# Earlier function loads on ScalarE, an earlier split of the third E tile, and an earlier input split for the second block, in a fused convolution and two-FFN kernel

## What was changed

- A helper `set_table` on ACT applies a function to the one-column tile `warm`. The table load then stands in front of this small instruction. It is called at the head of every E stage after a G stage (Exp), at the head of every G stage after an E stage (Sigmoid, ahead of `take_y`), for the softmax's Exp, and for Sigmoid right after it. A semaphore `table_set` orders the calls.
- In an E stage after a G stage, ACT and DVE make the high and low part of tile 1 ahead of the bend of tile 2 (of `below` and `hidden` on DVE), not behind it.
- In the first G stage, the x split of the second block stands at t = NG-3 = 9 instead of 10, ahead of that tile's `hi_part` and `lo_part`.

```diff
+            def set_table(func, before):
+                wait(act, table_set, before)
+                nc.scalar.activation(warm[:], warm[:], func).then_inc(table_set, 1)
+
             def g_phase(base, n, prev):
+                if prev == "E":
+                    set_table(ACT.Sigmoid, 2 * (n - 2) + 3)
                 for t in range(NG):
...
                     bend(base, t, ACT.Sigmoid, hid[2 * (t % 2)])
                     if prev is None and t + AHEAD < NG:
                         split_g_weights(t + AHEAD)
+                    if prev is None and t == NG - 3:
+                        split_x(1, 0)
+                        split_x(1, 1)
                     hi_part(base, t)
                     if prev == "E" and t == 2:
                         take_z(base, n - 2)
-                    if prev is None and t == NG - 2:
-                        split_x(1, 0)
-                        split_x(1, 1)
...
             def e_phase(base, n, prev, aside=None):
-
+                if prev == "G":
+                    set_table(ACT.Exp, 2 * n + 2)
                 for t in range(NE):
+
+                    early = prev == "G" and t == 2
+                    if early:
+                        hi_part(base, t - 1)
                     bend(base, t, ACT.Exp, hid[t % 4])
-                    if t or prev == "E":
+                    if (t or prev == "E") and not early:
                         hi_part(base, t - 1)
...
-            nc.scalar.activation(warm[:], warm[:], ACT.Exp)
+            set_table(ACT.Exp, 0)
             act.wait_ge(cw_step, 3)
             nc.scalar.activation(taps[:], taps[:], ACT.Exp).then_inc(cw_exped, 1)
+            set_table(ACT.Sigmoid, 1)
...
                     m = 2 * (t - (3 if prev else 2))
                     if 0 <= m < 2 * K:
                         tap(n + 1, m)
+                    if prev is None and t == NG - 3:
+                        split_x(1, 0, xs)
+                        split_x(1, 1, xs)
                     lo_part(base, t)
...
                 for t in range(NE):
+                    early = prev == "G" and t == 2
+                    if early:
+                        lo_part(base, t - 1)
                     dve.wait_ge(curve_done, base + t + 1)
```

More of the change, by code:

```diff
@@ L94, in ffn_kernel @@
         warm_set = sem("warm_set")
+        table_set = sem("table_set")
         cw_exped = sem("cw_exped")
@@ L616, in g_phase @@
                         take_z(n - 2)
-                    if prev is None and t == NG - 2:
-                        split_x(1, 0, xs)
-                        split_x(1, 1, xs)
             def e_phase(base, n, prev, aside=None):
                 for t in range(NE):
+                    early = prev == "G" and t == 2
+                    if early:
+                        lo_part(base, t - 1)
                     dve.wait_ge(curve_done, base + t + 1)
```

## The computation

```python
w = np.exp(w); w = w / (np.sum(w, axis=-1, keepdims=True) + 1e-09)
out = np.einsum('hk,bskhg->bshg', w, x_unf)          # x_unf: 7 shifted windows of x
gate = 1.0 / (1.0 + np.exp(-(x @ w_gate)))
val = x @ w_val
x = (gate * val @ w_out)
h = x @ w_in
g = np.where(h > 0.0, h, alpha * (np.exp(np.minimum(h, 0.0)) - 1.0))
return (g @ w_out)
```

## The kernel as it stood

| | us |
|---|---|
| three runs | 1248.43, 1249.48, 1249.89 (median 1249.48) |
| profiled execution | 1249.72 |
| its span (first to last instruction) | 1247.9 |
| PE matmul busy | 1211.0 (97% of the span) |
| DVE busy | 922.6 (74%) |
| ACT busy | 621.9 (50%) |
| POOL busy | 84.6 (7%) |
| mean granted clock of PE | 0.996 |

### Profiler output for the unedited kernel

The page is one execution under the profiler, slowest core; times in us unless marked ns, Lnnn a source line. Parts: engine busy times, 40 slices in busy tenths (PEclk is TensorE's granted clock), DMA queues, the critical chain, the costliest instruction groups (busy, mean ns, idle before and its releaser), DMA issues.

```text
span 1247.9 us, 27082 instructions
## 1 busy us (share of the span) xinstructions
PE 1211.0 (97%) x10220; PEld 967.6 (78%) x10220; DVE 922.6 (74%) x1503; ACT 621.9 (50%) x1053; POOL 84.6 (7%) x84
## 2 busy tenths in 40 slices
PE   5899999999999999999999999999999999999998
PEld 3797877878788787887878878787887878878776
DVE  7777777777777777777777787777777777777786
ACT  4445545355454544545445454554545545454554
POOL 2540001010010100101001010000101001010000
PEclk9999999999999999999999999999999999999999
DMA  6210100011010110100101001010101101001000
GB/s 196 86 36 19 48 18 21 25 34 29 17 34 16 30 29 17 34 30 17 29 17 35 28 17 29 17 46 17 30 16 34 29 17 34 30 17 29 18 2 26
DMA packets 14342, 39.09 MB, mean 31 GB/s; under 512 B 2288, under 2 KB 2288, under 8 KB 14320
## 3 DMA queue, kind: packets, MB, share of 16 engines
q1 hardware_dynamic: 14176, 38.78, 11.1%
q10 hardware_dynamic: 144, 0.01, 0.0%
HBM read 15.71 MB, written 6.29 MB: 18 GB/s over the span
## 4 chain that ended last, share of the span: by engine, by line
PE 89%; DVE 5%; issue 4%; ACT 1%; DMA 1%; DVEq 0%; ACTq 0%; SPq 0%
PE hid L218 49%; PE z_acc_a L249 13%; PE y_acc_a L249 10%; PE z_acc_b L249 9%; PE y_acc_b L249 6%; DVE below L624 2%; DVE h_split L569 1%; DVE hidden L627 1%; ACT curve L423 1%; PE z_acc_a L261 1%; PE z_acc_b L261 0%; DVE mixed L547 0%; DMA ys<-ys 0%; PE y_acc_a L261 0%; DVE hidden L606 0%
## 5 line engine op out<-in xcount | busy, mean ns | idle before, releaser
L218 PE MATMUL hid<-xs,gw 64*128 64x512 f32 x3240 | 622.2, 393 | 4.0 <-issue 4.0
L218 PEld LDWEIGHTS hid<-xs,gw 64*128 64x128 f32 x3240 | 487.3, 185 | 76.6 <-issue 4.4
L218 PE MATMUL hid<-ys,ew 64*128 64x512 f32 x2160 | 483.2, 393 | 0.0
L428 ACT CAST h_split<-hidden 128x512 fp32r<-128x512 f32 x448 | 276.4, 617 | 305.4 <-DVE hidden L606 286.3
L423 ACT ACTIVATE curve<-hid 128x512 f32<-128x512 f32 x448 | 266.8, 599 | 292.5 <-PE hid L218 291.8
L218 PEld LDWEIGHTS hid<-ys,ew 64*128 64x128 f32 x2160 | 360.0, 184 | 49.7
L569 DVE TENSOR_TENSOR h_split<-hidden,h_split 128x512 fp32r<-128x512 f32 x448 | 315.1, 703 | 62.1 <-ACT h_split L428 59.3
L606 DVE TENSOR_TENSOR hidden<-hid,curve 128x512 f32<-128x512 f32 x192 | 132.7, 691 | 129.8 <-PE hid L218 117.9
L249 PE MATMUL z_acc_a<-h_split,ew 64*128 64x512 f32 x720 | 192.6, 396 | 13.8 <-DVE h_split L569 13.8
L624 DVE TENSOR_SCALAR below<-curve 128x512 f32<-128x512 f32 x256 | 111.7, 436 | 113.1 <-ACT curve L423 104.8
L261 PE MATMUL z_acc_a<-h_split,ew 64*128 64x512 f32 x720 | 187.0, 392 | 0.0
(11 more groups left out here) (83 smaller groups left out, 942.2 us busy)
## 6 DMA issues: line engine op xcount, KB each, us to landing
x_in<-x_windows SPq DMA_DIRECT2D x16, 518.0 KB, 3.3
ys<-ys SPq DMA_DIRECT2D x32, 256.0 KB, 3.6
xs<-xs SPq DMA_DIRECT2D x32, 256.0 KB, 3.6
out<-z_out SPq DMA_DIRECT2D x16, 256.0 KB, 2.0
raw_g<-g_weights SPq DMA_DIRECT2D x12, 288.0 KB, 4.4
raw_e<-e_weights SPq DMA_DIRECT2D x8, 384.0 KB, 5.5
out<-z_out SPq DMA_DIRECT2D x16, 128.0 KB, 2.3
x_in<-x_windows SPq DMA_DIRECT2D x2, 259.0 KB, 2.9
```

Source lines behind the costliest of these rows:

```text
L218: return nc.tensor.matmul(acc[:], w[rows, at:at + P], inp[rows, features], start=s == 0, stop=s == HID - 1)
L428: nc.scalar.copy(h_split[:, t % RING, 0], hidden[:, t % RING]).then_inc(hi_done, 1)
```

## A guess before measuring

PE was taken to set the pace, its matmuls filling 75.18 us of a 76.1 us turn. Terms -16.4 -0.6 +4.5 -7.2 = -19.7 us against 1249.72 gave 1230.0 us, range 1225 to 1237.5.

## On the chip

Run time went down by 1.7%.

The changed kernel takes 1227.91 us (median of 4 runs, 1227.31 to 1228.39) against 1249.08 us for the one before (4 runs, 1248.43 to 1249.89): a ratio of 0.983, with a 95% interval of 0.9813 to 0.9847. It is faster by 21.2 us, 1.7%. 1230.0 was predicted, with a range of 1225 to 1237.5. The profiled execution took 1227.31 us, with a span of 1225.5 (before: 1247.9).

A forecast was written before the change was run, and what follows sets the result against it.

The forecast's parts named there:

- behind the loop: Fifteenth E head, in the E stage after the loop: loss falls from 0.90 to 0.28, gaining 0.6 us.
- the G head: Start of each G stage: early load delays tile 15's weights, costing 0.32 us, 14 times, 4.5 us.
- C: Start of the first bend on ACT in an E stage: forecast to move from 258.51 to 258.15.
- The E head: Start of each E stage after a G stage: PE's loss falls from 1.45 to 0.28 us, 14 times, 16.4 us.
- The step after tile 1: Tile 3's release in the E stage: fits by 0.06 us, costed at nothing, otherwise 0.3 us per head.
- The second block: PE's first matmul on `xs`: the earlier x split removes stall and slow clock, gaining 7.2 us.
- Rival 1: Both heads: a load between running instructions takes a second 1.28 us; 1267 us, slower; chance 0.02.
- Rival 2: E head: loop register work holds the load back, 6.2 us less gain, 1236 us; chance 0.15.
- Rival 3: Second block: the swap still comes late; half the gain 1233.5 us, all lost 1237; chance 0.12.
- Rival 4: G head costs nothing, 1225.5 us, chance 0.13, or double, 1234.5 us, chance 0.08.
- Rival 5: E head: the gain at tile 1 is handed to tile 3, 0.3 us each, 1234 us; chance 0.05.

The follow-up runs named there:

- the late split: The changed kernel with DVE's x split of the second block behind the low part of the same tile, ACT's left in place: 1229.19 us.
- the run that took it back: The changed kernel with the sigmoid load back in its old place at the G head, extra one-column tile allocated last: 1224.57 us.

## Afterwards

### Why the prediction was right

**The forecast's mechanism** held in each of its parts; three of its four terms were then measured alone, the fourth (behind the loop) is read from the trace, and they add up. Per turn, the load gives 0.48 and the order 0.80, and the G head takes 0.23: 1.05 us, as measured. By the medians, 6.4 for the load, 10.9 for the order and 6.2 for the x split, less 3.3 at the G heads, make 20.1 of 21.2 us. C was moved by the load, the low part by the order, and neither needed the other.

**The E head** was forecast to lose 0.28 us and lost 0.18. The term was mis-sized by the one-column ACTIVATE: the text gave it 0.10 to 0.22 and took the upper half, C = 258.15; it was 0.10, and C 258.05. The Trainium skill, page "ScalarE: Activation LUTs", section "What ACT_TABLE_LOAD costs", says that back-to-back ACTIVATEs overlap by some 93 ns; the 0.10 us from 248.53 to 248.63, for a row of 0.20, agrees, and would have given the lower value.

**The G head** was forecast to lose 0.32 and lost 0.25 by its trace, 0.23 by the run that took it back. That is at or just below the low end of the stated 0.26 to 0.38, for the same reason. Both together are 14 x 0.17 = 2.4 us by the waits; by the whole loop it is 2.8 (14.70 us gained, 11.9 forecast).

**The step after tile 1**: tile 3 was forecast to fit by 0.06 us, and no third wait appeared at any head.

**The second block** was forecast at 7.16 and gave 7.06 to 7.09 against the profiled execution. The text counted stall and slow clock as one; the late split shows that they are two, and that the 2.9 us of slow clock belonged to the long stall alone. By the medians the term was worth only 6.2, since most executions of the kernel before, by their mean clock, had less of the slow clock than the profiled one. So part of the accuracy is luck: against the measured gain of 21.2 us the forecast 19.7 was 2.8 too small in the loop, 1.0 too large here and 0.3 too large behind the loop, and these partly cancel.

**Behind the loop** the text counted 0.6 us and 0.33 came. The head itself gave 0.80 (from the last G cast to tile 1's weights 7.10 us, now 6.30). But in this E stage DVE also makes the last y split, and a wait further on grew. PE's weight loads in that stage, in the kernel before:

```profile
1176.57 0.18 PEld L249 LDWEIGHTS z_acc_a<-h_split,ew 64*128 64x128 f32 x1 [1.05 <-DVE h_split L569]
...
1185.90 0.18 PEld L249 LDWEIGHTS z_acc_a<-h_split,ew 64*128 64x128 f32 x1 [0.63 <-DVE h_split L569]
```

And in the changed kernel:

```profile
1152.91 0.18 PEld L250 LDWEIGHTS z_acc_a<-h_split,ew 64*128 64x128 f32 x1 [0.18 <-DVE h_split L582]
...
1153.69 0.18 PEld L250 LDWEIGHTS z_acc_a<-h_split,ew 64*128 64x128 f32 x1 [0.25 <-DVE h_split L582]
...
1163.50 0.18 PEld L250 LDWEIGHTS z_acc_a<-h_split,ew 64*128 64x128 f32 x1 [1.08 <-DVE h_split L582]
```

The wait of 0.63 us at 1185.90 became one of 1.08 at 1163.50. DVE's rows mark no wait from tile 0's product at 1150.51 to there, so a PE that is sooner only waits longer for the same low part. This is a gain given back later, and the prediction should have followed DVE's queue to its next gap in this one stage.

**Rival 1**, a load that takes far longer between two running instructions, is refuted by the rows: every load of the change is 1.28 us, with the next instruction within 0.02 us. The same section of the Trainium skill's page "ScalarE: Activation LUTs" adds 1.38 us of drain to a switch. In this case the trace does not agree: all 31 loads of the changed kernel start at most 0.04 us behind the end of the instruction before, and none shows it. **Rival 2** (the loop's head holds the load back) is refuted by 247.23. **Rival 3** was near: with the split behind the low part of its own step, a stall of 1.2 us was back. **Rival 4** (the G head costs nothing) gave 1225.5, 2.4 us from the result where the forecast was 2.1 off, so the time alone would hardly tell them apart; the mechanism does: the wait is there, 14 times, at about the forecast size and not the double. **Rival 5** did not occur.

### What to carry to other kernels

When a wait on one engine ends late, look at what that engine does between its last input and its first output, and move what does not depend on the input, such as a function load, into a gap that already exists; ahead of other queued work it only moves the lateness. Of a copy and a load that both fit, put first what another engine waits for. Give a short instruction between two others its overlap: it costs less than its row (here 0.10 us of 0.20).

### What was not expected

The place of the tiles in SBUF changed PE's pace: with `xs`, `ys` and `h_split` 0, 96 or 32 bytes above a multiple of 128, a slot took 0.2325, 0.2333 or 0.2343 us, and the changed kernel 1224.99, 1227.91 or 1231.81 us. A tile of four bytes, added for another purpose, was worth as much as one part of the change, and two runs had to be repeated before their parts could be told apart. Whoever adds a tile in an experiment should add it behind all others.
